# Angle by a sign on ScalarE, and the keys to the step's end taken from the rotated keys

## The diff under test

Before, VectorE compares a_re with zero (left_half), multiplies the angle's deviation by that (share_of_left) and adds it to the half angle (whole_angle). Now ScalarE takes the sign of a_re, VectorE multiplies by the sign, and ScalarE adds the constant. The keys that go into the state were two VectorE products (keys times growth to the end of the step, and that times sine and cosine); now they are one product of the already rotated keys with a growth that begins at the middle of each token's block of 16. Waits on the first of the two products are dropped, that of the loads of queries and keys among them.

```diff
+            def side_of_axis(m):                     # ScalarE, behind squares(i + 1)
+                act.wait_ge(load_a[m % 2], 64 * (m // 2 + 1))
+                if m > 0:
+                    act.wait_ge(side_turned, m)
+                act.activation(on_right[:, :, :], a_re_tok[m % 2][:, :, :], ACT.Sign, bias=least[:, :]).then_inc(side_ready, 1)
+            def whole_angle(m):                      # ScalarE, between take_keys(i - 1, 1) and take_keys(i - 1, 2)
+                act.wait_ge(side_turned, m + 1)
+                act.activation(angle[:, :, :], root[:, :, :], ACT.Identity, bias=quarter_pi[:, :]).then_inc(angle_ready, 1)
...
             def sine(m):                             # and cosine the same
                 if m > 1:
+                    act.wait_ge(q_rotated, m - 1)
                     act.wait_ge(k_rotated, m - 1)
-                    act.wait_ge(key_end_step, key_ends_before(m - 1))
...
-            def left_half(m):
-                vec.tensor_scalar(left[:, :, :], a_re_tok[m % 2][:, :, :], 0.0, None, ALU.is_lt).then_inc(left_ready, 1)
...
-            def share_of_left(m):
+            def angle_by_side(m):
                 vec.wait_ge(half_angled, m + 1)
-                vec.wait_ge(left_ready, m + 1)
-                vec.scalar_tensor_tensor(out=root[:, :, :], in0=square[:, :, :], scalar=-QUARTER_PI, in1=left[:, :, :], op0=ALU.add,
-                                         op1=ALU.mult).then_inc(left_shared, 1)
-            def whole_angle(m):
-                vec.scalar_tensor_tensor(out=angle[:, :, :], in0=root[:, :, :], scalar=-2.0, in1=square[:, :, :], op0=ALU.mult,
-                                         op1=ALU.add).then_inc(angle_ready, 1)
+                vec.wait_ge(side_ready, m + 1)
+                vec.scalar_tensor_tensor(out=root[:, :, :], in0=square[:, :, :], scalar=-QUARTER_PI, in1=on_right[:, :, :], op0=ALU.add,
+                                         op1=ALU.mult).then_inc(side_turned, 1)
...
             def keys_to_end(m):
-                grow = grow_end[m % 2]
-                vec.wait_ge(load_qk[m % 2], 64 * (m // 2 + 1))
+                vec.wait_ge(k_rotated, m + 1)
                 vec.wait_ge(grown_end, m + 1)
-                vec.tensor_tensor(grow[:, :, :], k_tok[m % 2][:, :, :], grow[:, :, :], ALU.mult).then_inc(key_end_step, 1)
-                vec.wait_ge(key_end_step, key_ends_before(m) + 1)
-                vec.wait_ge(sine_ready, m + 1)
-                vec.wait_ge(cosine_ready, m + 1)
                 if m > 1:
                     vec.wait_ge(kv_done, states_before(m - 1, 0))
-                rotated(k_end[m % 2], grow, m).then_inc(key_end_step, 1)
+                vec.tensor_tensor(k_end[m % 2][:, :, :, :], k_rot[:, :, :, :],
+                                  grow_end[m % 2][:, :, :].unsqueeze(2).to_broadcast([P, HH, 2, D]), ALU.mult).then_inc(key_end_step, 1)
...
-            keep(behind[:, :], -1, [[-1, P]], 1)
+            keep(behind.rearrange("p (n b) -> p n b", b=16), -8, [[-16, 8], [0, 16]], 1)
...
             def load_queries_keys(n):
                 if n > 1:
                     sync.wait_ge(q_scaled, n - 1)
                     sync.wait_ge(k_scaled, n - 1)
-                    sync.wait_ge(key_end_step, key_ends_before(n - 1) - (1 if with_state(n - 2) else 0))
```

More of the change, by code:

```diff
@@ L42, in build @@
     ROUNDER = 1.5 * 2.0 ** 23
-    CONSTS, VECTOR_CONSTS = 36, 4
+    CONSTS, VECTOR_CONSTS = 36, 6
     NESTED = 4
@@ L110, in build @@
         spans = sb("spans", [P, SPANS])
-        half_pi = sb("half_pi", [P, 1])
+        half_pi, quarter_pi, least = (sb(name, [P, 1]) for name in ("half_pi", "quarter_pi", "least"))
         a_re_tok, a_im_tok = ([arena.take([HH, D]) for i in range(2)] for x in range(2))
         q_tok, k_tok = ([arena.take([HH, D]) for i in range(2)] for x in range(2))
-        square, side, length, log, root, left = (arena.take([HH, D]) for x in range(6))
+        square, side, length, log, root, on_right = (arena.take([HH, D]) for x in range(6))
         angle = length
@@ L227, in build @@
                                         "divisor_logged", "divisor_inverted"))
-        bounded, la_ready, la_copied, tangent_ready, half_angled, left_ready, left_shared, angle_ready = (
-            sem(f"decay_{x}") for x in ("bounded", "la_ready", "la_copied", "tangent", "half_angled", "left_ready", "left_shared",
+        bounded, la_ready, la_copied, tangent_ready, half_angled, side_ready, side_turned, angle_ready = (
+            sem(f"decay_{x}") for x in ("bounded", "la_ready", "la_copied", "tangent", "half_angled", "side_ready", "side_turned",
                                         "angle_ready"))
@@ L267, in key_ends_before @@
         def key_ends_before(n):
-            return 2 * sum(with_state(m) for m in range(n))
+            return sum(with_state(m) for m in range(n))
         def heads(bl):
@@ L762, in _ @@
                     take_keys(i - 1, 1)
+                if i in STEPS:
+                    whole_angle(i)
+                if i - 1 in STEPS:
                     take_keys(i - 1, 2)
@@ L772, in _ @@
                     squares(i + 1)
+                    side_of_axis(i + 1)
                 if i in STEPS:
@@ L915, in square_sum @@
                                          op1=ALU.add).then_inc(summed_square, 1)
-            def left_half(m):
-                vec.wait_ge(load_a[m % 2], 64 * (m // 2 + 1))
-                if m > 0:
-                    vec.wait_ge(left_shared, m)
-                vec.tensor_scalar(left[:, :, :], a_re_tok[m % 2][:, :, :], 0.0, None, ALU.is_lt).then_inc(left_ready, 1)
             def divisor(m):
@@ L943, in tangent @@
                 vec.tensor_tensor(square[:, :, :], a_im_tok[m % 2][:, :, :], square[:, :, :], ALU.mult).then_inc(tangent_ready, 1)
-            def share_of_left(m):
+            def angle_by_side(m):
                 vec.wait_ge(half_angled, m + 1)
-                vec.wait_ge(left_ready, m + 1)
-                vec.scalar_tensor_tensor(out=root[:, :, :], in0=square[:, :, :], scalar=-QUARTER_PI, in1=left[:, :, :], op0=ALU.add,
-                                         op1=ALU.mult).then_inc(left_shared, 1)
-            def whole_angle(m):
-                vec.wait_ge(left_shared, m + 1)
-                vec.wait_ge(divisor_logged, m + 1)
-                vec.scalar_tensor_tensor(out=angle[:, :, :], in0=root[:, :, :], scalar=-2.0, in1=square[:, :, :], op0=ALU.mult,
-                                         op1=ALU.add).then_inc(angle_ready, 1)
+                vec.wait_ge(side_ready, m + 1)
+                vec.scalar_tensor_tensor(out=root[:, :, :], in0=square[:, :, :], scalar=-QUARTER_PI, in1=on_right[:, :, :], op0=ALU.add,
+                                         op1=ALU.mult).then_inc(side_turned, 1)
             def in_banks(t):
@@ L1109, in _ @@
             vec.memset(ones[:, :], 1.0).then_inc(vector_consts, 1)
+            vec.memset(quarter_pi[:, :], QUARTER_PI).then_inc(vector_consts, 1)
+            vec.memset(least[:, :], 1e-30).then_inc(vector_consts, 1)
             vec.memset(a_mats[:, :, :], 0.0).then_inc(vector_consts, 1)
@@ L1114, in _ @@
                 if i in STEPS:
-                    share_of_left(i)
-                    whole_angle(i)
+                    angle_by_side(i)
                 if i - 1 in STEPS:
@@ L1121, in _ @@
                     whole_part(i)
-                if i + 1 in STEPS:
-                    left_half(i + 1)
-                if i in STEPS:
                     part_of_turn(i)
@@ L1461, in load_decays @@
                     sync.wait_ge(tangent_ready, n - 1)
-                    sync.wait_ge(left_ready, n - 1)
+                    sync.wait_ge(side_ready, n - 1)
                 for dst, src in ((a_re_tok, a_re), (a_im_tok, a_im)):
@@ L1501, in load_all_ffn_weights @@
                 sync.wait_ge(q_scaled, N)
-                sync.wait_ge(key_end_step, key_ends_before(N))
                 sync.wait_ge(cosine_ready, N)
```

## The computation

```python
mag = np.sqrt(a_re * a_re + a_im * a_im)
scale = np.minimum(mag, 0.999) / (mag + 1e-06)
a_re_n, a_im_n = (a_re * scale, a_im * scale)
for t in range(S):                       # B, H, S, D = 4, 8, 768, 48
    new_re = ar * S_re - ai * S_im       # ar, ai: a_re_n, a_im_n at t
    new_im = ar * S_im + ai * S_re
    S_re, S_im = (new_re + k[t] v[t]^T, new_im)
    y[t] = q[t] S_re
...
x = x + gate * (relu(x @ w1[e]) @ w2[e])                       # tokens with x @ w_skip > 0
out = maximum(maximum(x @ w1, x @ w2), x @ w3) @ w_out
```

## Baseline

| what | value |
|---|---|
| time, three runs | 1007.67, 983.93, 1004.31 us; median 1004.31 us |
| the profiled execution: time, span | 982.17 us, 980.4 us |
| TensorE busy, granted clock | 873.8 us (89%), 0.882 |
| VectorE busy | 549.9 us (56%) |
| ScalarE busy | 469.0 us (48%) |
| the chain that ended last: PE, ACT, issue, DVE, DMA | 77%, 7%, 6%, 5%, 4% |

### Profiler output for the unedited kernel

The page is one execution under the profiler, slowest core; times in us unless marked ns, Lnnn a source line. Parts: engine busy times, 40 slices in busy tenths (PEclk is TensorE's granted clock), DMA queues, the critical chain, the costliest instruction groups (busy, mean ns, idle before and its releaser), DMA issues.

```text
span 980.4 us, 21529 instructions
## 1 busy us (share of the span) xinstructions
PE 873.8 (89%) x9314; PEld 777.6 (79%) x9314; DVE 549.9 (56%) x744; ACT 469.0 (48%) x636; POOL 66.6 (7%) x85
## 2 busy tenths in 40 slices
PE   2578999989988999999459999968999999999997
PEld 1366887887878888888459999966898989898987
DVE  3689697877889669745547677522313131413231
ACT  6878667858887668531136565411212121212111
POOL 3000000000000000000022353310000000000000
PEclk9579689878888879767569999987999999999999
DMA  8213222531541350161365576312010101000000
GB/s 171 56 33 67 49 70 47 114 84 34 115 102 51 80 114 11 41 221 57 133 221 197 184 243 217 112 42 73 1 65 1 65 1 58 7 33 1 25 9 33
DMA packets 155047, 79.31 MB, mean 81 GB/s; under 512 B 128131, under 2 KB 149404, under 8 KB 154946
## 3 DMA queue, kind: packets, MB, share of 16 engines
q1 hardware_dynamic: 152898, 72.39, 26.8%
q0 software_dynamic: 2048, 5.46, 1.6%
HBM read 61.36 MB, written 17.32 MB: 80 GB/s over the span
## 4 chain that ended last, share of the span: by engine, by line
PE 77%; ACT 7%; issue 6%; DVE 5%; DMA 4%; SPq 0%; POOL 0%; POOLq 0%; ACTq 0%; DVEq 0%
PE bank L591 8%; PE scores L575 8%; PE sums_bank L575 8%; PE bank L575 7%; PE bank L514 7%; PE bank L385 5%; PE bank L384 5%; PE bank L331 5%; PE bank L399 3%; DMA arena<-x_rows,arena 3%; PE sums_bank L312 3%; PE bank L422 3%; PE scores L367 2%; PE sums_bank L323 2%; PE sums_bank L298 2%
## 5 line engine op out<-in xcount | busy, mean ns | idle before, releaser
L1016 DVE TENSOR_TENSOR arena<-arena 96x512 f32<-96x512 f32 (+1 forms) x96 | 98.4, 1083 | 6.3 <-PE bank L385 2.5
L886 ACT ACTIVATE ffn_h_high<-arena 128x512 fp32r<-128x512 f32 x36 | 22.8, 632 | 154.6 <-DVE arena L1320 154.6
L385 PE MATMUL bank<-arena 128*128 128x48 f32 x384 | 87.7, 330 | 0.0
L708 ACT ACTIVATE arena<-bank 96x512 f32<-96x512 f32 x96 | 53.8, 587 | 64.6 <-PE bank L331 64.6
L384 PE MATMUL bank<-arena 96*128 96x48 f32 x320 | 76.3, 328 | 0.9 <-ACT arena L724 0.9
L331 PE MATMUL bank<-ident,arena 128*96 128x128 f32 x384 | 67.7, 328 | 9.4 <-DVE arena L981 8.7
L385 PEld LDWEIGHTS bank<-arena 128*128 128x128 f32 x384 | 74.5, 249 | 0.0
L358 PE MATMUL scores<-arena 96*32 96x32 f32 x1536 | 59.3, 206 | 11.3 <-issue 7.9
L331 PEld LDWEIGHTS bank<-ident,arena 128*96 128x96 f32 x384 | 55.0, 163 | 18.1 <-DVE arena L981 10.3
L1317 DVE TENSOR_TENSOR arena<-bank,arena 128x512 f32<-128x512 f32 x18 | 12.5, 692 | 98.1 <-PE bank L575 98.1
L384 PEld LDWEIGHTS bank<-arena 96*128 96x128 f32 x320 | 64.6, 250 | 1.0 <-issue 1.0
(11 more groups left out here) (204 smaller groups left out, 2351.7 us busy)
## 6 DMA issues: line engine op xcount, KB each, us to landing
arena<-in_moe_w SPq DMA_DIRECT2D x24, 512.0 KB, 4.6
arena<-in_moe_w SPq DMA_DIRECT2D x8, 1536.0 KB, 7.5
x_rows<-arena SPq DMA_DIRECT2D x24, 192.5 KB, 2.8
arena<-in_a_re SPq DMA_DIRECT2D x24, 192.0 KB, 3.8
arena<-in_a_im SPq DMA_DIRECT2D x24, 192.0 KB, 3.8
arena<-in_q SPq DMA_DIRECT2D x24, 192.0 KB, 3.7
arena<-in_k SPq DMA_DIRECT2D x24, 192.0 KB, 3.7
arena<-in_v SPq DMA_DIRECT2D x24, 192.0 KB, 3.6
```

Of the source, the lines that this page charges most:

```text
L385: ins = pe.matmul(y, a_mats[:, hh, :], v_tok[n % 2][:, hh, :], start=(c == 0), stop=True)
L708: act.activation(dst[m % 2][0:2 * D, 4 * g4:4 * g4 + 4, :].rearrange("p a t -> p (a t)"), tr_bank[turn[kind, 4 * m + g4]][0:2 * D, :], ACT ...
L1016: return vec.tensor_tensor(dst, src, factors[m % 2][0:2 * D, :, col:col + count].unsqueeze(3).to_broadcast([2 * D, HH, count, 16]), ALU.mult)
```

## Forecast, written ahead of the run

The prediction took TensorE to bound the recurrence. From the median of before, 1004 us, it expected minus 2 to minus 6 us, mostly from waits for VectorE, and predicted 998 us, range 976 to 1011 us.

## Timing with the edit

Change in run time: +1.3%.

The changed kernel takes 1002.08 us (median of 4 runs, 997.64 to 1010.96). Over the runs compared here the kernel before has a median of 999.21 us (983.93 to 1007.67, 4 runs). The ratio is 1.013, interval 1.0071 to 1.0189. Runs more than 1.5% above the fastest of the same kernel are left out of that ratio, so it is not the ratio of the two medians. With 6 more runs, against 29 of the kernel before (median 993.5 us), the ratio was 1.0105 (1.0054 to 1.0156): 10 us with an uncertainty of 5.

What follows compares the result with a forecast made beforehand.

Steps and rivals of the forecast that it cites:

- In the recurrence TensorE is the limit: In windows of one step's length TensorE is busy 32 to 34 of 36 us; the waits there are nearly all matmuls.
- little of either lies on the path: Of 27.4 us taken from VectorE and 19.9 us given to ScalarE, little was to affect the path.
- the issue waits in the scores: Waits inside TensorE's scores, taken as 6.8 us in four gaps, said to start behind no semaphore.
- The angle's chain keeps its length: In the angle's computation, ScalarE's added constant was to replace VectorE's second product, leaving the length unchanged.
- 0.83 us for each of the two functions: Price of the sign and the constant on ScalarE in each step, 19.9 us of busy time in all.
- The sign delays sine and cosine by 0.83 us: Before the rotation: this delay against VectorE arriving 0.54 us sooner, so the rotation was to start about as before.
- VectorE's 27 us less: VectorE's busy time, 27.4 us less over the steps; 2 to 6 us off the path, mostly waits for VectorE.
- The strongest way to the other side: High-clock steps: ScalarE later, its functions delay the sums, 20 us; with lower clock 1026 us. Slower by over 2%: 0.11.

## Review

### Why the prediction was wrong

The main cause: the angle's last operation, adding a constant, was moved from VectorE to ScalarE and stands there in a fixed order ahead of a table load and of the exponentials of the spans (the growth over parts of a step), for which TensorE's sums of the angles wait. It delays these exponentials by 0.97 us in a step: in the sixth step 0.54 us waiting for VectorE's product and 0.94 us of its own, less 0.39 us that ScalarE waited at that place before and 0.1 us of overlap with the next function. TensorE had some 0.75 us of slack there in seven steps, so 0.22 us each shows; it had none in the second, third and ninth step, which lose 0.97 us each; the first, where nothing else runs, loses 2.0 us. That is 2.0 + 3 x 0.97 + 7 x 0.22 = 6.5 us. With this constant alone put back on VectorE the kernel took 994.66 us against 1000.38 us, 5.7 us less, its ratio to the kernel before fell from 1.0105 to 1.0029, and the interval from TensorE's span sums to its sums of the angles was as before in every step at the high clock. With the constant added twice that interval grew by another 0.82 us a step, from 6.90 to 7.72 us, and the ratio was 1.0187.

The forecast was 998 us and 2 to 6 us less than before, with a range of 976 to 1011 us. The measured 1002.08 us lies in the range, and by luck: the forecast started from 1004 us, the median of three runs, and 29 later runs of the kernel before had a median of 993.5 us. The direction was wrong, since the ratio's whole interval lies above 1. Point by point:

- "In the recurrence TensorE is the limit", and of the work moved, "little of either lies on the path": this is the step that failed. TensorE was busy 32 to 34 of 36 us, but busy shares don't say how late the others are. In the sixth step ScalarE was through with the exponentials of the spans only 0.85 us before the sums of the angles began, and in the second, third and ninth TensorE was already waiting there, for 2.6, 0.9 and 0.9 us. The forecast took the chain's share of TensorE as slack of the others and did not look at which wait ends last before the sums of the angles. The view of waits made that easy to miss: it puts these three waits down to "issue", though each ended 0.10 us after ScalarE was done. The forecast also read only one of three lines of the issue waits in the scores: with the other two they are 12.9 us in nine gaps, not 6.8 us in four.
- "The angle's chain keeps its length, since ScalarE's constant takes the place of VectorE's second product": true for the angle (2.83 us from the start of the half angle to the end of the angle before and 2.81 after, in the sixth step) and beside the point. Before, VectorE did that product while ScalarE went on in its own order, to the copies of the keys, the table load and the exponentials, so two engines worked side by side; after, both lie on ScalarE, one behind the other. In the first step the sums of the angles began 4.05 us behind the start of the span sums before, and 6.03 us after.
- 0.83 us for each of the two functions: right in the sum, by luck. The record of the sign is 0.919 us long and that of the constant 0.935 us, that of the absolute value of the same size, from which the price was taken, 0.827 us. But functions that follow each other on ScalarE without a wait overlap by some 0.1 us: with the constant added twice, the second began 0.84 us after the first. So ScalarE's busy time rose by 19.8 us, as forecast. The Trainium skill, "ScalarE: Activation LUTs", section "What ACT_TABLE_LOAD costs", states that a bias given as a column of one value per partition adds about 93 ns to a function. The trace agrees, 92 and 108 ns; both new functions have such a bias, the absolute value has none.
- The sign delays sine and cosine by 0.83 us but VectorE comes 0.54 us sooner, so the rotation was to start about as before: wrong where the pipeline fills. From the first step's sums of the angles to the rotation it was 9.27 us before and 10.07 us after, and the next step's sums of logarithms came 16.1 us behind them and not 15.3. The sign also delays the very first sums of logarithms, from 14.7 to 15.4 us. In the second step TensorE waits 0.4 us for the rotated keys (0.7 us in a second trace), where it did not wait before. Together that is some 1.9 us by the traces. From the third step on the rotation often starts later too, by up to 3.2 us, but TensorE comes for the rotated tiles at least 0.5 us later still. In the times the sign's part isn't separated: with the constant back on VectorE and the sign still on ScalarE the ratio's interval, 0.9984 to 1.0075, holds 1.
- VectorE's 27 us less were to be worth 2 to 6 us: they were worth nothing that can be measured. With the keys' part alone, which takes the product of 0.94 us from ten steps and leaves the angle as it was, the kernel took 993.9 us against 993.5 us, ratio 1.0035 (0.9998 to 1.0073). With the constant back on VectorE, VectorE was busy 18 us less than before (531.7 and 549.9 us), and the ratio was 1.0029. In the changed kernel VectorE waits 2.0 us in each step for ScalarE to copy the keys out, where it went straight on before.
- The strongest way to the other side was named rightly (ScalarE as the later partner, each function in its fixed order delaying the sums) and sized at 20 us. It cost 6.5 + 1.9 = 8.4 us by the traces, and 10 us with an uncertainty of 5 by the times. The whole price of a function came due only in the steps without slack.
- The earlier loads of queries and keys, from the wait that was dropped, cost nothing that shows: the kernel with the keys' part alone has them, and the waits put down to issue in the scores and the products of keys and values sum to 21.5 us in its trace, to 21.8 us before.

What stays open: the two profiled executions differ by 18.3 us, 8.4 of which are explained. In the changed kernel's first trace the waits put down to issue sum to 26.4 us, 4.6 more than before; in its second trace to 21.7 us, so these don't come with the change. The run-out from the last sums of the angles to the first matmul of the expert lists took 67.0 us before and 67.0 us with the keys' part alone, 72.4 and 68.6 us in the two traces of the changed kernel, and 68.5 to 70.9 us in the four other kernels with the sign on ScalarE; whether the change has a part in that wasn't tried. The totals of single traces can't tell: the last sums of the angles began at 410.5 us before and at 422.4 us after, but at 418.6 us with the keys' part alone and at 418.1 us with the angle's part alone. Why TensorE's clock falls in one execution and not in another wasn't tried.

### What to carry to other kernels

Before moving an operation to an engine that is "only half busy", find what that engine does next in its fixed order and who waits for it, and measure how long that has been ready before it is taken: here that slack was under 1 us at an engine busy 48% of the span. Two operations that run on two engines side by side and meet at one wait are no longer parallel if both go to one engine; the sum of busy time hides that. A wait that the view puts down to "issue" can still be a wait for another engine: look at what the instruction waits for in the program, and at what ended just before it started. An interval between two fixed marks in every step, which another engine pins to one value (6.90 us, then 7.72 us), shows a cause that times with a spread of 2.4% show only faintly.

### What the runs showed of the hardware

The record of a ScalarE function with a bias read from a column is 0.92 to 0.94 us long at 768 columns, one without 0.83 to 0.85 us. Two that follow each other without a wait overlap by some 0.1 us (208.43 to 209.27 us, the first of them 0.94 us long). Adding the same constant on VectorE took 0.56 us in the kernel that had it there. The Trainium skill, "ScalarE: Activation LUTs", section "Rules for kernel authors", sends additions to VectorE rather than ScalarE. This case agrees (0.56 us there, 0.935 us on ScalarE), and beyond the price of one operation the place in the chain counted.

A table load took 1.28 us each time. There are five in a step and not four, before and after (21 and 14 in 7 steps between 100 and 350 us): the set of logarithms is loaded at the end of a step and again at the start of the next (at 206.36 and 222.33 us before) with no other set between. What leaving out the second load would save wasn't tried.

In the first step the 32 matmuls of the span sums took 5.3 us in the changed kernel's first trace (from 23.9 to 29.2 us), against 2.88 us in its sixth step, though its granted clock is shown as 1.00 from 20 to 30 us. In its second trace they took 2.97 us; of the eight traces four have 5.3 us and four 2.9 to 3.0 us. For these first matmuls that column alone doesn't tell the rate.
